# Layer 1 of a convolution and two feed-forward layers: turns rounded by an integer output, the chain up to g in one step, all rounding of g on ScalarE

## What was changed

ACT writes h + 0.25 as a 32-bit integer, so that the conversion rounds it; DVE subtracts 0.25 and h from that integer; ACT takes Sin of the result without a bias, and the Abs pass is gone. The round, the subtraction, Sin and the product g of a pair now all stand in the same step (c+3) on ACT and DVE; the late order of some steps is gone. The rounding of g to g_hi is done by ACT for all eight pairs (of pair c+2, between the round and Sin of pair c+3), none of it by DVE. The convolution's instructions stand in other steps. Some waits for weight pieces at the start differ.

```diff
-ROUND = 1.5 * 2.0**23
+QUARTER = 0.25
...
-        s1 = Signals(sem, 1, hi_on_act=(6, 7))
+        s1 = Signals(sem, 1, hi_on_act=tuple(range(PAIRS)))
...
-        mix_steps = {3: 3, 4: 3, 5: 2, 6: 2, 7: 3, 8: 1}
+        mix_steps = {3: 2, 4: 3, 5: 2, 6: 3, 7: 2, 8: 2}
...
-        def is_late(c):
-            return c >= 1 and (c + LEAD) % PAIRS in (LEAD + 2, LEAD + 3)
...
-                if is_late(c):
-                    second_product(pe, s1, layers[0], i, c)
                 if pair_exists(i, c + LEAD):
...
-                if c >= 0 and pair_exists(i, c) and not is_late(c):
+                if c >= 0 and pair_exists(i, c):
                     second_product(pe, s1, layers[0], i, c)
...
# ACT
-                act.activation(phase[:, n, :], slots[n][:],
-                               ACT.Identity, bias=ROUND).then_inc(s1.inner, 1)
-            def fold(i, c):
...
-                act.activation(phase[:, n, :], phase[:, n, :], ACT.Abs).then_inc(s1.folded, 1)
+                act.activation(phase[:, n, :].bitcast(I32), slots[n][:],
+                               ACT.Identity, bias=QUARTER).then_inc(s1.inner, 1)
...
-                act.wait_ge(s1.folded, pairs(i, c + 1))
-                act.activation(phase[:, n, :], phase[:, n, :], ACT.Sin,
-                               bias=math.pi / 2, scale=-TWO_PI).then_inc(s1.func, 1)
+                act.wait_ge(s1.reduced, pairs(i, c + 1))
+                act.activation(phase[:, n, :], phase[:, n, :], ACT.Sin, scale=-TWO_PI).then_inc(s1.func, 1)
...
-                if not is_late(c):
-                    round_turns(i, c + LEAD)
-                fold(i, c + 2)
-                g_hi_on_act(act, s1, i, c + 1)
-                cosine(i, c + 2)
-                if is_late(c):
-                    round_turns(i, c + LEAD)
+                round_turns(i, c + LEAD)
+                g_hi_on_act(act, s1, i, c + 2)
+                cosine(i, c + LEAD)
...
# DVE
-                dve.scalar_tensor_tensor(phase[:, n, :], phase[:, n, :], ROUND, slots[n][:],
+                dve.scalar_tensor_tensor(phase[:, n, :], phase[:, n, :].bitcast(I32), QUARTER, slots[n][:],
                                          ALU.subtract, ALU.subtract).then_inc(s1.reduced, 1)
...
-                if not is_late(c):
-                    reduce_turns(i, c + LEAD)
-                activation(i, c + 2)
+                reduce_turns(i, c + LEAD)
+                activation(i, c + LEAD)
                 if c >= 1 and k == 2 and tile_exists(i, t + 1):
                     lo_part_b(dve, s1, mixed[:, 1, :], i, t + 1)
                 for m in mixes:
                     mix(dve, i, t + 2, m)
-                if pair_exists(i, c + 2):
-                    g_hi_on_dve(dve, s1, i, c + 2)
-                if is_late(c):
-                    reduce_turns(i, c + LEAD)
```

More of the change, by code:

```diff
@@ L24 @@
 F32R = mybir.dt.float32r
+I32 = mybir.dt.int32
 ALU = mybir.AluOpType
@@ L64, in __init__ @@
         self.reduced = sem(f"reduced{n}")
-        self.folded = sem(f"folded{n}")
         self.func = sem(f"func{n}")
@@ L188, in mixed_ffn_kernel @@
         STAGE_ONLY = 5
-        G_PIECES = 5
         stage_of = [0, 1, 2, 3, 4] + [STAGE_ONLY] * (2 * PIECES - STAGE_ONLY)
@@ L516, in round_turns, with cosine @@
                 act.wait_ge(s1.h_ready, pairs(i, c + 1))
-                act.activation(phase[:, n, :], slots[n][:],
-                               ACT.Identity, bias=ROUND).then_inc(s1.inner, 1)
-            def fold(i, c):
+                act.activation(phase[:, n, :].bitcast(I32), slots[n][:],
+                               ACT.Identity, bias=QUARTER).then_inc(s1.inner, 1)
+            def cosine(i, c):
                 if not pair_exists(i, c):
@@ L640, in step @@
                 t, k = body(c)
-                if c == 1 - LEAD:
-                    dve.wait_ge(w_lo, G_PIECES)
+                if c < 2 - LEAD:
+                    dve.wait_ge(w_lo, EARLY_PIECES + c + LEAD)
                 mixes = []
```

## What the kernel has to compute

```python
# x: (4, 4096, 192); w: (8 heads, 7 taps) after a softmax; w_in: (192, 2048); w_out: (2048, 192)
x = conv(x, w)                        # out[s] = sum_k w[head, k] * x[s - 6 + k]
h = x @ moe_w_in;  g = h * cos(h);                          x = g @ moe_w_out
h = x @ moe2_w_in; g = where(h > 0, h, exp(min(h, 0)) - 1); out = g @ moe2_w_out
```

## Baseline

| | before |
|---|---|
| time, median of 3 | 2455.29 us (2454.93 to 2455.36) |
| profiled execution: its own time, its span | 2453.79 us, 2452.0 us |
| PE busy | 2403.5 us (98%) |
| DVE busy | 1650.4 us (67%) |
| ACT busy | 1587.4 us (65%) |
| POOL busy | 1367.6 us (56%) |

### Its profile

How to read it: one execution, slowest core, us unless ns; L and a number is a source line. 1 busy time by engine, 2 the same in 40 slices (tenths; PEclk the granted TensorE clock), 3 DMA queues, 4 the chain that set the end, 5 groups by cost and what they waited for, 6 DMA issues and landing times.

```text
span 2452.0 us, 31206 instructions
## 1 busy us (share of the span) xinstructions
PE 2403.5 (98%) x10688; PEld 1968.6 (80%) x10688; DVE 1650.4 (67%) x1840; ACT 1587.4 (65%) x1810; POOL 1367.6 (56%) x589
## 2 busy tenths in 40 slices
PE   5999999999999999999999999999999999999999
PEld 3788888888888888887878888888888888888887
DVE  7889898898988989888774444444444444444443
ACT  4777777777777777778775555555555555555554
POOL 1555555555555555565665555555555555555554
PEclk9999999999999999999999999999999999999999
DMA  3010010100101101011101101101100101101100
GB/s 95 18 35 26 26 34 17 34 30 21 34 17 34 34 17 43 27 49 38 52 30 33 39 26 32 38 26 32 38 26 32 38 26 32 38 26 32 39 13 13
DMA packets 84095, 79.27 MB, mean 32 GB/s; under 512 B 25681, under 2 KB 62545, under 8 KB 84049
## 3 DMA queue, kind: packets, MB, share of 16 engines
q1 hardware_dynamic: 84049, 78.67, 10.6%
HBM read 49.29 MB, written 29.36 MB: 32 GB/s over the span
## 4 chain that ended last, share of the span: by engine, by line
PE 66%; ACT 10%; issue 9%; DVE 7%; POOL 6%; DVEq 0%; DMA 0%; POOLq 0%; ACTq 0%; SPq 0%
PE acc_a L271 19%; PE acc_b L277 13%; PE slot L252 7%; PE slot L256 7%; PE slot L255 7%; PE slot L253 7%; PE slot L254 7%; POOL g_lo L369 6%; ACT phase L526 4%; DVE phase L626 2%; ACT phase L534 2%; DVE mixed L580 2%; ACT phase L517 2%; DVE g_hi L357 1%; DVE g L637 1%
## 5 line engine op out<-in xcount | busy, mean ns | idle before, releaser
L369 POOL TENSOR_TENSOR g_lo<-g,g_hi 128x1024 fp32r<-128x1024 f32 x512 | 1254.8, 2451 | 1055.6 <-DVE g_hi L357 857.6
L875 DVE SCALAR_TENSOR_TENSOR g<-phase,slot 128x1024 f32<-128x1024 f32 x256 | 312.6, 1221 | 613.9 <-ACT phase L846 595.8
L844 ACT ACTIVATE phase<-slot 128x1024 f32<-128x1024 f32 x256 | 263.4, 1029 | 495.6 <-PE slot L256 495.6
L252 PE MATMUL slot<-xa_hi,in_a_hi 128*128 128x512 f32 x1024 | 404.5, 395 | 14.6 <-DVE g L637 5.7
L637 DVE TENSOR_TENSOR g<-phase,slot 128x1024 f32<-128x1024 f32 x256 | 311.4, 1216 | 150.3 <-ACT phase L534 148.9
L253 PE MATMUL slot<-xa_lo,in_a_hi 128*128 128x512 f32 x1024 | 400.2, 391 | 0.0
L255 PE MATMUL slot<-xb,in_b_hi 128*128 128x512 f32 x1024 | 400.1, 391 | 0.0
L254 PE MATMUL slot<-xa_hi,in_a_lo 128*128 128x512 f32 x1024 | 400.0, 391 | 0.0
L256 PE MATMUL slot<-xb,in_b_lo 128*128 128x512 f32 x1024 | 399.6, 390 | 0.0
L517 ACT ACTIVATE phase<-slot 128x1024 f32<-128x1024 f32 x256 | 262.1, 1024 | 197.3 <-PE slot L256 197.2
L357 DVE CAST g_hi<-g 128x1024 fp32r<-128x1024 f32 x448 | 347.1, 775 | 10.1
(11 more groups left out here) (75 smaller groups left out, 2432.1 us busy)
## 6 DMA issues: line engine op xcount, KB each, us to landing
x_raw<-mid SPq DMA_DIRECT2D x64, 256.0 KB, 2.8
x_raw<-in_x SPq DMA_DIRECT2D x32, 384.0 KB, 3.5
out<-out_t SPq DMA_DIRECT2D x32, 384.0 KB, 2.6
mid<-y_a SPq DMA_DIRECT2D x32, 256.0 KB, 2.1
mid<-y_b SPq DMA_DIRECT2D x32, 256.0 KB, 2.2
x_t<-mid SPq DMA_DIRECT2D x64, 128.0 KB, 3.3
x_raw<-in_x SPq DMA_DIRECT2D x32, 128.0 KB, 3.3
stage<-in_moe_w_out SPq DMA_DIRECT2D x4, 512.0 KB, 4.1
```

Source lines behind the costliest of these rows:

```text
L252: pe.matmul(dst, lhsT=layer.in_a_hi[:, f], rhs=xa_hi[:, b, :], start=True, stop=False)
L369: pool.tensor_tensor(g_lo[:, c % G_BUFS, :], g[:, c % 2, :], g_hi[:, c % G_BUFS, :].bitcast(F32), ALU.subtract).then_inc(s.g_lo_ready, 1)
```

## A guess before measuring

Before, TensorE bounds layer 1; after, DVE and ACT in turn. Their chain makes a tile 39.4 us against 38.1, so thirty tiles add 39 us, layer 2 unchanged: 2493 us, between 2464 and 2530.

## On the chip

Change in run time: +6.7%.

| | before | after |
|---|---|---|
| time, median | 2455.11 us | 2619.2 us (2616.42 to 2622.03, 4 runs) |
| ratio | 1 | 1.0668 (95% interval 1.065 to 1.0687) |
| span of the profiled execution | 2452.0 us | 2617.6 us |
| first and last `y_a` copy of layer 1 | 88.2 and 1270.4 us | 96.5 and 1435.7 us |

The kernel became 164 us slower. The copies `y_a`, one for each tile, place the loss: 8.3 us before the first, 157.0 us between the first and the last (1339.2 against 1182.2), nothing behind the last (1181.9 us to the end against 1181.6). So a tile of layer 1 is on average 5.1 us longer; in the steady part it takes 42.7 us (`y_a` at 139.18 and, 22 tiles later, 1077.97) where it took 38.1. The steady tiles, up to the 24th copy, make 105.1 us of the loss. The next six, in which POOL also prepares weights of layer 2, make 52.5 us (283.6 against 231.2).

What follows compares the result with a forecast made beforehand.

Steps and rivals of the forecast that it cites:

- TensorE sets the pace before: Layer 1 before the change: TensorE is the limit, busy for 396.7 of 400 us; a tile takes 38.1 us.
- The idle Sin in every pair: DVE in layer 1: subtraction 1.21, Sin 1.06, g 1.22 us plus hand-overs, 3.55 us a pair, eight times 28.4.
- The sum: DVE's list per layer 1 tile: pairs, convolution, small items less overlaps 38.5 us, input copies 0.9 more, 39.4 against 38.1.
- Twelve convolution instructions at 0.755 us: DVE's convolution in a layer 1 tile: adds 9.1 us, duration taken from the kernel before.
- The way it named to a faster kernel: DVE's convolution gets shorter, the chain fits TensorE's time, idle 3.3 us per 400 return: about 2440 us; over 0.2% faster, chance 0.12.
- The price of a late DVE: Layer 1: DVE and ACT in turn become the limit, 1.3 us more in each of thirty tiles, 39 us added.
- Abs and the rounding taken away: Layer 1: rounding of g leaves DVE; Abs leaves ACT, which gets that rounding; no size given.
- Layer 2 unchanged: After layer 1: layer 2 takes as long as before, adding nothing to the 39 us.

## Looking back

### Why the prediction was right in its direction and wrong in its size

The kernel was predicted at 2493 us (2464 to 2530) and took 2619.2, against 2455.1 before. The main cause of the 164 us is one instruction in each steady tile, and two in each of five later tiles. The change lets ACT round all of g, so that POOL's subtraction g_lo (g minus its rounded part) is released by ACT and no longer by DVE's own rounding behind the convolution. In the sixth step of a steady tile the third convolution instruction now starts 0.07 us after g_lo and takes 2.88 us in place of 0.75. With the same convolution instructions spread over other steps, and nothing else altered, none of them was long in the tiles after the first, and the kernel took 2478.3 us in place of 2619.2: 140.9 of the 164.1 us were gone, most or all of it the meeting. With the convolution put where it fills DVE's idle time, the kernel took 2650.9 us while g_lo met it in most steps, and 2427.2 us once POOL waited for it. That the rounding on ACT brought the meeting about is read from what releases g_lo in the timelines; no run put the rounding alone back on DVE, and the change moved the convolution too.

The Trainium skill, "SBUF — State Buffer", section "Who interferes with whom", says that a VectorE instruction with two inputs in SBUF contends with a GpSimd instruction that reads SBUF, and that the one that comes later is blocked for the whole of the other's instruction. The trace agrees: the convolution reads its two inputs from SBUF and ended 0.55 us after g_lo did, while the subtraction and g, with one input in PSUM, took 1.21 us beside POOL in the kernel before.

Point by point:

- **TensorE sets the pace before: right.** The profile had it busy for 396.7 of 400 us. With the integer rounding alone it is busy for all 400, and the kernel takes 2422.6 us.
- **The idle Sin in every pair: right, and over-sized.** g behind the subtraction of the same pair makes DVE wait, measured 1.13 us before each g. The sum made a tile of 39.4 us of it; the kernel without the meeting, with the same instructions on DVE, had 38.3 us. There two convolution instructions lengthened a step of DVE by 1.25 us (4.80 from subtraction to subtraction, against 3.55), 0.63 each, where the sum had 0.755 less 0.04. Twelve times the difference of 0.09 is the 1.1 us. The 0.755 was a busy time, from which the overlap of these neighbours is already left out, so the sum took it off twice; it stood too high even so, because in the kernel before some of these instructions were stretched (median 746 ns, mean 795, longest 1020).
- **Twelve convolution instructions at 0.755 us: this step failed.** The duration was taken from a kernel in which the rounding on DVE kept g_lo away from most of the convolution. In the steady tiles eleven took about 0.75 us and one 2.88; in five tiles near the end of layer 1 two of the twelve did. The prediction saw that the rounding of g moved to ACT and counted it as work taken off DVE; it didn't ask what that rounding released, and when. The way it named to a faster kernel even had the convolution get shorter. Where the meeting was taken away it did (747 ns on average with the convolution spread, against 795), but not in the kernel as changed.
- **The price of a late DVE: under-sized.** The sum added a lengthening of DVE's list to the tile as it was. In fact 2.1 us more on DVE made the steady tile 4.4 us longer (42.7 against 38.3 with the convolution spread). DVE was already late by the idle Sins, so that TensorE waited 0.8 us a tile for the output copy even without the meeting, and 3.7 with it. After that wait TensorE ran at the lower of its two levels (1.2 in place of 2.4 GHz; granted clock 0.65 over 4.9 us, its 14 matmuls took 4.9 us where 0.227 us each make 3.2): 1.7 us more. 2.9 and 1.7 make 4.6, against the 4.4 measured.
- **Abs and the rounding taken away: not priced.** The prediction's sum put nothing on the part that helps. The integer rounding alone made the kernel 32.5 us faster; the rest of the change cost 197 us on top of it.
- **Layer 2 unchanged: right.** From the last output copy of layer 1 to the end it took 1181.9 us against 1181.6.
- **The start was left out.** The first output copy came 8.3 us later. Five convolution instructions before it were long (2.8 to 2.9 us) where three were before; with the convolution spread three were, and the copy came 2.7 us later (91.0 against 88.2). TensorE's wait for the low part of one weight, `out_a_lo`, grew from 4.7 to 13.7 us, but explains little: in the kernel with the idle time filled and POOL's wait it was 13.7 too, and the first copy came at 89.0.

Without the meeting 51 us are left between the kernel with the convolution spread (2478.3 us) and the one with DVE's idle time filled and POOL waiting (2427.2). The output copies place them in the two profiled executions, which are 47.0 us apart: 1.9 us before the first copy (90.97 against 89.04), 25.8 in the next 23 tiles (to 971.78 against 944.09), and 19.3 in the six in which weights of layer 2 are prepared (to 1218.41 against 1171.45). The 25.8, 1.1 us a tile, are DVE's list with its idle Sins, whose eight steps take 38.3 us there against the 37.2 of TensorE's work; why the six tiles lose 3.2 us each stays open.

### What to carry to other kernels

An instruction that moves to another engine also moves the release of what waits for it: list what that starts, and which instructions of a third engine will then run beside it. Take a duration from the old trace only with its neighbours in time, and look at minimum, median and maximum; a mean of 926 ns was eleven instructions of 745 ns and one of 2.88 us in a tile. Before an order is judged, move the instructions that collide: here a change of a few numbers in a list gave back 140.9 of 164.1 us.

### What the runs showed of the hardware that was not expected

A meeting of 2.4 us of POOL's work stops a convolution instruction on VectorE outright: started 0.07 us behind g_lo, it took 2.88 us in place of 0.75 and ended 0.55 us after g_lo. The instruction that scales by one tap, with a single tensor as input, also in SBUF, was stopped as well in the kernel with the idle time filled and no wait of POOL: two took 2.93 us in place of 0.88, the first started 0.15 us behind g_lo. The same section of the Trainium skill's "SBUF — State Buffer" counts `tensor_scalar` among the operations that can enter a two-port mode, when their operands meet its conditions, and then contend. The trace agrees that it contends; which mode it ran in is not shown.

TensorE's clock was at its full level in the steady tiles of the kernel with the spread convolution (granted 1.00 over 300 to 700 us) although it waited about 0.8 us in each. In the kernel as changed, behind a wait of 3.7 us, it fell to the lower level in the tile shown.
